# Clustered attention: rough scores by whole query tiles, another beginning, and dummy products in TensorE's waits

## What was changed

The rough scores go by whole tiles: two products of 384 columns each fill two banks, and one reduction on VectorE over both (768 columns) writes the negated row maximum where the transposes read it; the buffer of half maxima and the joining step go away. There are 12 units a pair in place of 24, and outside the beginning each takes both banks of `ps_x`, so that a unit waits for the maximum of the one just before it. The last two whole tiles of a pair come in the pair's own slots. In the beginning, VectorE writes the first head's rounded queries itself, ScalarE takes over other copies of pair 0 and the rounded keys of pair 1, all maxima of pair 0's first head come ahead of pair 1's choice of clusters, and pair 1's masks and spread move behind the first exact scores; GpSimd prepares the rest of pair 1 inside the first pair's slots. TensorE gets dummy products (`warm`, 128x384 bf16, into a bank that is not in use) between the steps of the beginning.

```diff
 SLOTS = 2 * KC
-UNITS = 4 * KC
-OWN = 5
+UNITS = 2 * KC
+OWN = 2
 G = 32
...
-    def rough_bank(q, n):
-
-        if isinstance(q, int) and q == 0 and n < 2 * KC and n % 4 >= 2:
-            return ps_s[:, n % 2, 0:HALF]
-        return ps_x[:, n % 2, 0:HALF]
+    def rough_banks(q, n):
+
+        if isinstance(q, int) and q == 0 and n < KC and n % 2:
+            return ps_s[:, 0:2, 0:HALF]
+        return ps_x[:, :, 0:HALF]
...
         first = isinstance(p, int) and p == 0
-        own = 2 * KC if first else OWN
+        own = KC if first else OWN
         if not back:
-            counts = [2, 2, 1] + [0] * (SLOTS - 3)
+            counts = [1, 1] + [0] * (SLOTS - 2)
         elif first:
-            counts = [3, 4, 3, 3, 2, 3, 2, 3, 2, 3, 1, 2]
+            counts = [1, 2, 1, 2, 1, 1, 2, 1, 1, 2, 1, 1]
         else:
-            counts = [2] * SLOTS
+            counts = [1] * SLOTS
...
-            query_masks(0, 0)
-            pool.wait_ge(q_zeroed, 2)
-            for h in range(2):
-                rows = slice(h * D, (h + 1) * D)
-                high(q1[0][h][rows, :], qraw[0][rows, :]).then_inc(q1_in[h], 16)
-                pool.drain()
-            for h in range(2):
-                rows = slice(h * D, (h + 1) * D)
-                high(q2[0][h][rows, :], qraw[0][rows, :]).then_inc(second_in[h], 16)
-                pool.drain()
...
+            def first_key_low(h):
...
                 pool.wait_ge(k1_in[h], 16)
                 pool.tensor_tensor(k2[0][h][rows, :], kraw[0][rows, :], f32(k1[0][h][rows, :]),
                                    ALU.subtract).then_inc(second_in[h], 16)
...
+
+            def first_query_low(h):
+                rows, other = slice(h * D, (h + 1) * D), slice((1 - h) * D, (2 - h) * D)
+                pool.wait_ge(q1_in[h], 16)
+                pool.tensor_tensor(q2[0][h][other, :], qraw[0][rows, :], f32(q1[0][h][rows, :]),
+                                   ALU.subtract).then_inc(second_in[h], 16)
+                pool.drain()
+
+            pool.wait_ge(onehot_step, 5)
+            first_key_low(0)
+            query_masks(0, 0)
+            pool.wait_ge(q_zeroed, 2)
+            first_query_low(0)
+            first_key_low(1)
+            first_query_low(1)
+            for done in (kl_done, qh_done, ql_done):
                 pool.sem_inc(done, 1)
...
-        def step(p, i, place, more):
+        def step(p, i, place, more, first=False):
             q = p + 1
             prob_low(p, 0)
+            if first:
+                key_low(q, i)
             query_masks(q, i)
             prob_low(p, 1)
-            if more:
+            if first:
+                query_high(q, i)
+                query_low(q, i)
+            elif more:
                 key_high(q + 1, 1 - i, place + i)
             prob_low(p, 2)
-            if more:
+            if first:
+                key_high(q + 1, 1 - i, place + i)
+            elif more:
                 key_low(q + 1, 1 - i)
             prob_low(p, 3)
             if more:
                 value_parts(q, i, place)
             prob_low(p, 4)
+            if first:
+                key_low(q + 1, 1 - i)
             if more:
                 query_high(q + 1, 1 - i)
...
         first_parts()
         value_parts(0, 0, 0)
-        key_high(1, 1, 0)
-        query_high(1, 1)
-        key_low(1, 1)
-        query_low(1, 1)
-        with pool.Fori(0, PAIRS // 2 - 1) as it:
+        step(0, 1, 0, True, True)
+        step(1, 0, 1, True)
+        with pool.Fori(1, PAIRS // 2 - 1) as it:
...
+        def first_high(tile, h, done):
+            rows = slice(h * D, (h + 1) * D)
+            act.activation(tile[0][h][rows, :], qraw[0][rows, :], ACT.Copy).then_inc(done[h], 16)
+
         keep_onehots(0)
         for h in range(2):
             key_masks(0, 0, h)
-        for h in range(2):
-            key_high2(0, h)
-        keep_onehots(1)
+        key_high2(0, 0)
+        act.wait_ge(q_zeroed, 2)
+        first_high(q2, 0, second_in)
+        first_high(q1, 1, q1_in)
+        first_high(q2, 1, second_in)
+        key_high2(0, 1)
+        act.wait_ge(qk_in[1], 32)
+        act.sem_inc(kh_done, 1)
+        act.activation(kh[:, :], kraw[1][:, :], ACT.Copy).then_inc(kh_done, 1)
         max_rows(0, 0, 0)
         exps(0, 0, True)
+        keep_onehots(1)
...
-            h, t, half = n // (2 * KC), n % (2 * KC) // 2, n % 2
-            if n % (2 * KC) == 0:
+            h, t = n // KC, n % KC
+            if t == 0:
                 pe.wait_ge(k1_in[h], 16 * (q + 1))
-                pe.wait_ge(q1_in[h], 16 * (q + 1))
+                if isinstance(q, int) and q == 0 and h == 0:
+                    pe.wait_ge(q1_in[h], 8)
+                else:
+                    pe.wait_ge(q1_in[h], 16 * (q + 1))
                 pe.wait_ge(parts_pool, 3 * q + 2 + h)
                 pe.wait_ge(parts_act, 2 * q + 1 + h)
-            if isinstance(q, int) and q == 0 and n < 2 * KC:
-                if n >= 4:
-                    pe.wait_ge(halfmax_ready, n - 3)
+            if isinstance(q, int) and q == 0 and n < KC:
+                if n == KC // 2:
+                    pe.wait_ge(q1_in[h], 16)
+                if n >= 2:
+                    pe.wait_ge(rowmax_ready, n - 1)
             else:
-                pe.wait_ge(halfmax_ready, UNITS * q + n - 1)
+                pe.wait_ge(rowmax_ready, UNITS * q + n)
             r = slice(0, ROWSA[h])
-            pe.matmul(rough_bank(q, n), q1[i][h][r, t * P:(t + 1) * P],
-                      k1[i][h][r, half * HALF:(half + 1) * HALF], start=True, stop=True).then_inc(rough_ready, 1)
+            for half in range(2):
+                mm = pe.matmul(rough_banks(q, n)[:, half, :], q1[i][h][r, t * P:(t + 1) * P],
+                               k1[i][h][r, half * HALF:(half + 1) * HALF], start=True, stop=True)
+            mm.then_inc(rough_ready, 1)
 
         def max_rows(q, h):
-            pe.wait_ge(max_step, 2 * q + h + 1)
+            pe.wait_ge(rowmax_ready, UNITS * q + KC * (h + 1))
...
+                if isinstance(p, int) and p == 0 and n == 0:
+                    for half in range(2):
+                        spread(1, half, ps_v[:, half, :])
+                if isinstance(p, int) and p == 0 and n == 1:
+                    pe.wait_ge(q_zeroed, 4)
...
-                pe.matmul(ps_x[:, 0, 0:HALF], onesb[:, :], onehot[:, 0:HALF // G, :].rearrange("p t c -> p (t c)"),
-                          start=True, stop=True)
+                pe.matmul(ps_s[:, 2, 0:HALF].rearrange("p (a b) -> p a b", a=3), onesb[:, :],
+                          onesb[:, :].unsqueeze(1).to_broadcast([P, 3, P]), start=True, stop=True)
 
         pe.wait_ge(setup_dve, 1)
-        warm(10)
...
                 sims(0, 0, 0, x, t)
-        for t in range(KC):
-            sims(1, 1, 0, 0, t, ps_v[:, 0, :])
+        for x in range(2):
+            for t in range(KC):
+                sims(1, 1, 0, x, t, ps_v[:, 0, :])
+                if t % 3 == 2:
+                    warm(1)
         masks(0)
-        for t in range(KC):
-            if t == KC // 2:
-                spread(0, 0)
-                spread(0, 1, ps_v[:, 1, :])
-            sims(1, 1, 0, 1, t, ps_v[:, 0, :])
-        for n in range(2 * KC):
-            if n == 2 * KC - 2:
-                pe.wait_ge(q_zeroed, 2)
-                masks(1)
+        warm(6)
+        spread(0, 0)
+        spread(0, 1, ps_v[:, 1, :])
+        warm(3)
+        for n in range(KC):
             rough(0, 0, n)
+            warm(2)
         max_rows(0, 0)
-        spread(1, 0, ps_v[:, 0, :])
-        spread(1, 1, ps_v[:, 1, :])
+        warm(5)
         scores(0, 0, 0, 0)
         scores(0, 0, 0, 1)
-        pe.wait_ge(q_zeroed, 4)
+        pe.wait_ge(q_zeroed, 2)
+        masks(1)
         step(0, 0, 0, True, True, True)
...
+        dve.memset(onesb[:, :], 1.0).then_inc(setup_dve, 1)
         dve.memset(cblk[:, :, :], 0.0)
         dve.memset(onehot[:, :, :], 0.0)
-        dve.memset(onesb[:, :], 1.0)
...
-        def low(q, i, h):
-
-            rows, other = slice(h * D, (h + 1) * D), slice((1 - h) * D, (2 - h) * D)
-            dve.wait_ge(q1_in[h], 16)
-            dve.tensor_tensor(q2[i][h][other, :], qraw[i][rows, :], f32(q1[i][h][rows, :]),
-                              ALU.subtract).then_inc(second_in[h], 16)
-
-        def half_maximum(q, n):
-
+        def row_maximum(q, n):
+
...
+            h, t = n // KC, n % KC
             dve.wait_ge(rough_ready, UNITS * q + n + 1)
-            dve.tensor_reduce(halfmax[:, n // 2, n % 2:n % 2 + 1], rough_bank(q, n), AX.X,
-                              ALU.max).then_inc(halfmax_ready, 1)
-
-        def maximum(q, h):
-
-            dve.wait_ge(halfmax_ready, UNITS * q + 2 * KC * (h + 1))
-            tiles = halfmax[:, KC * h:KC * (h + 1), :].rearrange("p (a t) c -> p a t c", a=2)
-            dve.tensor_reduce(maxcol[:, h, :, :, 0].rearrange("p t a -> p a t"), tiles, AX.X, ALU.max,
```

(58 more changed lines are left out.)

## The program it belongs to

```python
batch, n_heads, seq, head_dim = (2, 8, 768, 64)       # 16 clusters; d_model 512
q_assign = np.argmax(np.einsum('bhsd,hcd->bhsc', q_n, c_n), axis=-1)
k_assign = np.argmax(np.einsum('bhsd,hcd->bhsc', k_n, c_n), axis=-1)
mask = q_assign[:, :, :, None] == k_assign[:, :, None, :]
scores = scale * np.matmul(q, k.transpose(0, 1, 3, 2))
scores = np.where(mask, scores, -1000000000.0)
scores = scores - np.max(scores, axis=-1, keepdims=True)
attn = np.exp(scores)
attn = attn / (np.sum(attn, axis=-1, keepdims=True) + 1e-09)
return np.matmul(attn, v).astype(np.float32)
# then: x -> r * (relu(xk @ w_k)**2 @ w_v), r = sigmoid(xr @ w_r)
# then: u = x + token mixing of x;  u + relu(u @ w_ch1) @ w_ch2
```

## The kernel as it stood

| what | value |
|---|---|
| time, median of 3 runs | 710.36 us (708.61 to 711.17) |
| the profiled execution's own time, and its span | 709.97 us, 708.2 us |
| PE busy in the span | 683.7 us (97%) |
| DVE, ACT, POOL busy | 377.5, 297.9, 213.8 us |
| chain that ended last, share by engine | PE 80%, DVE 11%, issue 4%, ACT 2% |
| mean granted clock of TensorE | 0.971 |

### One profiled run, no edit

The page is one execution under the profiler, slowest core; times in us unless marked ns, Lnnn a source line. Parts: engine busy times, 40 slices in busy tenths (PEclk is TensorE's granted clock), DMA queues, the critical chain, the costliest instruction groups (busy, mean ns, idle before and its releaser), DMA issues.

```text
span 708.2 us, 10890 instructions
## 1 busy us (share of the span) xinstructions
PE 683.7 (97%) x3739; PEld 631.0 (89%) x3739; DVE 377.5 (53%) x664; ACT 297.9 (42%) x631; POOL 213.8 (30%) x181
## 2 busy tenths in 40 slices
PE   7699999999999999989999999999999999999998
PEld 5487878888888887789999999998999999999998
DVE  5837587777778777975672544457422130230210
ACT  1336776676777777864261524212120120120210
POOL 7665665656665649100000000249000000000000
PEclk7559999999999999999999999999999999999999
DMA  7080707062542603131000000262000000000000
GB/s 226 2 222 1 197 4 201 24 178 59 142 108 48 146 11 118 31 103 48 0 0 0 0 0 1 83 185 90 1 1 24 22 0 33 11 0 33 11 11 33
DMA packets 29952, 42.69 MB, mean 60 GB/s; under 512 B 15328, under 2 KB 18144, under 8 KB 29920
## 3 DMA queue, kind: packets, MB, share of 16 engines
q1 hardware_dynamic: 29920, 42.28, 21.4%
HBM read 22.61 MB, written 3.15 MB: 36 GB/s over the span
## 4 chain that ended last, share of the span: by engine, by line
PE 80%; DVE 11%; issue 4%; ACT 2%; POOLq 1%; DMA 1%; DVEq 0%; ACTq 0%
PE ps_s L1007 8%; PE ps_s L1008 8%; PE ps_s L1009 8%; PE ps_v L1008 8%; PE ps_v L1009 8%; PE ps_v L1007 8%; PE ps_v L904 7%; PE ps_s L880 4%; PE ps_x L857 4%; PE ps_s L881 3%; DVE halfmax L1232 3%; PE ps_s L818 2%; PE ps_x L1007 2%; PE ps_x L1008 2%; PE ps_x L1009 2%
## 5 line engine op out<-in xcount | busy, mean ns | idle before, releaser
L1232 DVE TENSOR_REDUCE halfmax<-ps_x 128x1 f32<-128x384 f32 x186 | 101.1, 553 | 57.7 <-PE ps_x L857 56.2
L543 POOL TENSOR_TENSOR plo<-whole,phi 128x768 fp32r<-128x768 f32 x42 | 76.7, 1825 | 66.1 <-ACT phi L643 65.3
L857 PE MATMUL ps_x<-k,q 128*128 128x384 f32 (+1 forms) x186 | 90.6, 490 | 5.9 <-DVE halfmax L1232 4.6
L794 ACT ACTIVATE h2h<-ps_s 128x384 fp32r<-128x384 f32 x48 | 23.6, 492 | 155.4 <-PE ps_s L1009 155.4
L904 PE MATMUL ps_v<-probs,vones 128*128 128x384 f32 x200 | 81.5, 495 | 0.1
L880 PE MATMUL ps_s<-q,k 128*128 128x384 f32 x192 | 72.0, 375 | 0.5 <-ACT q L632 0.5
L1421 DVE SCALAR_TENSOR_TENSOR h2l<-ps_s,h2h 128x384 fp32r<-128x384 f32 x48 | 26.7, 557 | 74.6 <-ACT h2h L794 74.6
L881 PE MATMUL ps_s<-q,k 97*128 97x384 f32 (+1 forms) x192 | 66.4, 346 | 0.0
L1008 PE MATMUL ps_s<-ul,c1h 128*128 128x384 f32 x192 | 64.2, 335 | 0.0
L1007 PE MATMUL ps_v<-h2h,c2h 128*128 128x384 f32 x192 | 64.2, 334 | 0.0
L1009 PE MATMUL ps_v<-h2h,c2l 128*128 128x384 f32 x192 | 64.2, 334 | 0.0
(11 more groups left out here) (180 smaller groups left out, 1706.3 us busy)
## 6 DMA issues: line engine op xcount, KB each, us to landing
stage<-in_w_ch SPq DMA_DIRECT2D x8, 768.0 KB, 4.6
k<-kh SPq DMA_DIRECT2D x28, 192.0 KB, 3.5
q<-qh SPq DMA_DIRECT2D x28, 192.0 KB, 3.6
qraw<-in_q_t SPq DMA_DIRECT2D x8, 384.0 KB, 4.6
kraw<-in_k_t SPq DMA_DIRECT2D x8, 384.0 KB, 4.9
vones<-in_v SPq DMA_DIRECT2D x16, 192.0 KB, 4.4
out_t<-result SPq DMA_DIRECT2D x16, 192.0 KB, 1.9
k<-kl SPq DMA_DIRECT2D x14, 192.0 KB, 3.8
```

The lines of the kernel that those rows point to most:

```text
L543: pool.tensor_tensor(plo[k % 2][:, :], whole[k % 2][:, :], f32(phi[k % 2][:, :]), ALU.subtract).then_inc(plo_done, 1)
L857: pe.matmul(rough_bank(q, n), q1[i][h][r, t * P:(t + 1) * P], k1[i][h][r, half * HALF:(half + 1) * HALF], start=True, stop=True).then_inc( ...
L1232: dve.tensor_reduce(halfmax[:, n // 2, n % 2:n % 2 + 1], rough_bank(q, n), AX.X, ALU.max).then_inc(halfmax_ready, 1)
```

## Timing with the edit

Slower: a run takes 1.8% more time than it did.

The changed kernel takes 723.3 us (median of 4 runs, 722.29 to 726.06) against 710.76 us (708.61 to 712.91) for the kernel before in the same comparison: 1.018 times as long, 95% interval 1.015 to 1.021. The profiled execution took 722.62 us, with a span of 720.8 us.

A forecast was written before the change was run, and what follows sets the result against it. Bounds: a chain through all engines at the beginning, then always-busy TensorE from 52 us. The terms, 4.5 + 5.5 - 2 + 2 = 10 us, took 710.4 to about 700.5 us; predicted 701, with 694 to 707.5 us for 8 times in 10.

The forecast's parts named there:

- The beginning's chain: Before the first exact scores: six whole maxima without pair 1's choice between them; first slot gains about 4.5 us.
- The clock: From 34.57 to 50.5 us: dense dummy products raise TensorE's clock before the first slot, saving 5.5 us.
- GpSimd: Inside the first pair: GpSimd gets the splits of pair 1, which gives back some 2 us.
- The waits in the pairs: TensorE's waits for half maxima from 52 us on: 2 of 4.1 us go.
- the way to the other side: Clock stays half, dummies cost up to 5.8 us, one rough unit in flight delays masks and maxima: 714 us; slower 0.06.

The follow-up runs named there:

- the half-tile kernel: The kernel before with the new beginning and its dummy products, rough scores still by half tiles, 24 units a pair, two in flight: 703.75 us, ratio 0.9905.

## Looking back

### Why the prediction was wrong

The change was forecast to take 10 us off; it added 12.5 us. The main cause: rough scores by whole tiles, put into the kernel before without the new beginning, take it from 710.7 to 731.2 us, since TensorE then waits in every pair for ScalarE's key masks and for VectorE's maxima. The new beginning put in without the whole tiles takes it to 703.75 us. The two add up to the measured result.

**The beginning's chain, forecast at 4.5 us: the size was right, by two misses that cancel.** The first exact scores start at 30.29 us instead of 34.57, 4.3 us earlier. The sum put the last maximum near 26.5 us and it ended at 28.5, so that the scores' start, forecast at 28.5 us, was 1.8 us late. It then took off 1.5 us for pair 1's choice of clusters behind the scores, of which the trace shows 0.6 us of waits. With the new beginning alone, ScalarE begins to write the maxima of a pair's second head 7.7 us earlier than before in pair 0 (48.4 against 56.1 us) and 7.2 us earlier in the last pair, and the time is 7.0 us shorter.

**The clock, forecast at 5.5 us, less 2 us for GpSimd: near in sum, the share of each not shown.** The step was: at half clock TensorE did 19 products in 5 us and at full clock 58 in 10, so the 15.9 us at half clock shrink by a third if dummy products raise the clock first. The dummies did raise it, to full by about 20 us in the changed kernel. From the writing of pair 0's first maxima to that of its second head's it is 22.7 us in the kernel before, at half clock for nearly 18 of them, and 19.1 us with the new beginning alone, at half clock for under 3: 3.6 us less, where the two terms make 3.5. But the work of GpSimd and ScalarE was rearranged in the same stretch, and no run changes the clock alone. Taking the dummies out leaves half clock only until about 35 us, against 51 in the kernel before. It put the end of that stretch off by 1.6 us with half tiles and by 3.1 us with whole ones; in the whole time it made 705.95 us of 703.75 and 721.4 us of 723.3, neither clear of noise. So the clock counts in the first slots, and how much of it reaches the end is open. Chain, clock and GpSimd were forecast at 8 us together, and the new beginning alone gave 7.0. The kernel before was said to be busy all the time at half clock; the rows show this from 45 to 50 us, and from 40 to 45 us TensorE was busy for 4.26 us. The Trainium skill's page "TensorE: Matmul & The Clock Gate", in "Part 1: The HAM clock gate", has the array at half clock by default and released by activity. The traces agree as to the two levels: the same weight load took 0.33 us at a granted clock of 0.50 and 0.19 us at 1.00.

**The waits in the pairs, forecast at 2 us less: wrong, and the step that decided the result.** The sum took 4.1 us of waits as the most that this place could be worth and looked at VectorE's work, which did fall by 12.4 us. It left out that a unit now takes both banks, so that a product waits for the reduction just ahead of it. The danger was named as part of the way to the other side, but priced at 714 us together with a slow clock, with a chance of 0.06. Pairs took 35.5 us instead of 32.3. The runs divide it in this way:

- Key masks. The next pair's first unit had come in slot 2 behind the exact scores; now it comes at the head of slot 2, and ScalarE writes its masks behind the exponentials of slot 1. TensorE waited 7.2 us for them, 1.0 to 1.8 us at a time, and with the masks written one slot earlier, nothing else changed, the kernel took 712.0 us instead of 723.3. With the units one slot later it took 711.65 us. Not all of the difference is the masks: the changed kernel's profiled execution also had half clock between 255 and 259 us, where the one with early masks had full clock. What that is worth isn't measured by itself; the same step between two pairs took 1.6 us less in the changed kernel without dummy products, whose clock didn't fall there. The kernel before shows no wait for the masks at all, since it had just enough room: the trace has them written at 181.49 us and the product at 182.68 us, 0.35 us behind their end.
- Maxima. With the masks in time, 10.7 to 11.2 us of waits for a maximum remain. They come from VectorE's other work ahead of a reduction together with the single unit in flight: with the units one slot later and the divisions left out they fell to 1.8 us and the time from 711.65 to 700.7 us, while in the half-tile kernel, with two units in flight, leaving out the same divisions changed nothing (703.75 and 704.3 us). Holding the half-tile kernel to one unit in flight took it to 748.8 us. Laying VectorE's other work elsewhere got little of this back: 709.5 us with whole tiles at the best, and one layout made it 714.5.
- What was expected of whole tiles does exist. With the divisions left out they are 3.6 us faster than half tiles (700.7 and 704.3 us).

In all, a term that was looked up correctly (4.1 us of waits) was used as a bound on a change that does away with the very thing that kept it small.

### What to carry to other kernels

A wait that isn't in the profile may be absent because there is 0.3 us of room; before an instruction is moved forward or a buffer is given up, look at when each thing it waits for lands, and at what the engine that frees the buffer has to do in between. Merging two small units into one saves on fixed costs, but where it takes both buffers it turns every lump of other work ahead of the consumer into a wait of the producer. And before runs are sorted by their granted clock, hold the record against the length of a weight load or product whose size is known: a record of 1.00 at the start can stand over products at half speed.

### What the runs showed of the hardware

**Two-input operations of VectorE stand still behind GpSimd's subtraction.** The product of the division, 128x128 from two tiles in SBUF, takes 0.29 us alone; in the changed kernel's timeline one took 1.86 us:

```profile
173.47 1.83 POOL L521 TENSOR_TENSOR ql<-qraw,qh 128x768 fp32r<-128x768 f32 x1 [0.26 <-issue]
173.60 1.86 DVE L1271 TENSOR_TENSOR xt<-xt,sums 128x128 f32 x1
```

It began 0.13 us behind GpSimd's subtraction and ended 0.16 us behind its end. Another, of the same shape, began 0.2 us ahead of a subtraction and was not held up:

```profile
171.18 0.29 DVE L1271 TENSOR_TENSOR xt<-xt,sums 128x128 f32 x1
171.38 1.82 POOL L547 TENSOR_TENSOR plo<-whole,phi 128x768 fp32r<-128x768 f32 x1 [0.97 <-ACT phi L654]
```

The one-hot step took 2.07 us in the same way, and 0.55 us in the run in which it came ahead of the subtraction. Reductions from PSUM kept to 0.94 to 0.96 us whatever GpSimd did. The Trainium skill's page "SBUF — State Buffer", in "Who interferes with whom", says that `tensor_tensor` with both inputs in SBUF contends with GpSimd's reads, and that `tensor_reduce` on trn2 never does; the traces agree. Having the one-hot step ahead of the subtraction rather than behind its start is worth 1.5 us of VectorE.

**A granted clock of 1.00 at the start of a record need not be the clock of the array.** With whole tiles alone the record gave 1.00 until 41 us, while a weight load of 128x128 took 0.33 us and a product of 384 columns 0.52 us, as in the kernel before at 0.50; at full clock they took 0.19 and 0.34 us. A mean granted clock of one run can hide such a stretch.

**The granted clock falls to half again in the middle of the attention in some executions**, as between 255 and 259 us of the changed kernel, with TensorE busy for 4.98 of the 7 us from 247 to 254 us ahead of it. Without the dummy products TensorE was busy for 5.12 of 7 us in the stretch that answers to it (248 to 255 us), and the clock stayed at 1.00; that step between two pairs took 35.3 us with the fall and 33.7 without.
